# Ordering a weight load behind a row load, and moving weight splits by one or two steps

## The diff under test

Four edits. (1) The wait for the two early parts' rows moves ahead of the loads of expert 1's weights. (2) The second expert's eight pieces are split in steps 2, 3, 4, 5 (two), 6 and 7 (two) instead of one in each of steps 0 to 7. (3) The low quarters of the first expert go to attention tiles 21, 22 and 23 instead of 20, 21 (two) and 22, and the fourth to the stretch after the attention, ahead of the last group's routing. (4) The third row tile of part 2 is transposed inside the last early down chunk, behind its second tile, instead of after it.

```diff
--- before.py
+++ after.py
@@ -49,7 +49,8 @@
 ROWS_AT = {11: (0,), 16: (1,), 20: (2,)}
 FLAG_AT = 22
 FIRST_W_HIGH = {16: (0,), 18: (1,), 19: (2,), 20: (3,)}
-FIRST_W_LOW = {20: (0,), 21: (1, 2), 22: (3,)}
+FIRST_W_LOW = {21: (0,), 22: (1,), 23: (2,)}
+SECOND_W = {2: (0,), 3: (1,), 4: (2,), 5: (3, 4), 6: (5,), 7: (6, 7)}
 ROWS_WITHIN = 2
 EARLY = 2
 PACE = {(0, 0): 12, (0, 2): 13, (0, 4): 14, (1, 0): 17, (1, 2): 18, (1, 4): 19, (2, 0): 21, (2, 2): 22}
@@ -531,11 +532,11 @@
             load(0, 1)
             for q in range(LAST):
                 scatter(q, q)
+            for i in range(EARLY_PARTS):
+                pool.wait_ge(xg_in[i], 32)
             for j in range(2):
                 pool.wait_ge(first_split, 2 * j + 2)
                 load(1, j)
-            for i in range(EARLY_PARTS):
-                pool.wait_ge(xg_in[i], 32)
             scatter(LAST, LAST)
             for j in range(2):
                 pool.wait_ge(second_split, 4 * j + 4)
@@ -777,7 +778,8 @@
                 i, c = divmod(s, FK)
                 m_h_high(s)
                 if i == 0:
-                    second_w_high(c)
+                    for n in SECOND_W.get(c, ()):
+                        second_w_high(n)
                     if c == 2:
                         route_exp(LAST, LAST)
                     if 0 <= c - SECOND_ROWS_AT - 1 < M_TILES[1]:
@@ -1070,7 +1072,7 @@
                                   start=q == 0 and k == 0, stop=q == 2 and k == DK - 1)
                 done.then_inc(m_up, 1)
 
-            def m_down_chunk(s):
+            def m_down_chunk(s, rows_behind=None):
                 i, c = divmod(s, FK)
                 e, off, n = PARTS[i]
                 pe.wait_ge(m_hlo, s + 1)
@@ -1097,6 +1099,8 @@
                                       start=c == 0 and q == 0, stop=c == FK - 1 and q == 2)
                     if c == FK - 1:
                         done.then_inc(m_y_ps, 1)
+                    if j == rows_behind:
+                        m_rows(i + 1, 2)
                 if c != FK - 1:
                     done.then_inc(m_down, 1)
 
@@ -1225,8 +1229,8 @@
 
             for j in range(2):
                 m_rows(EARLY_PARTS, j)
-            m_down_chunk(EARLY_STEPS - 1)
-            for j in range(2, M_TILES[EARLY_PARTS]):
+            m_down_chunk(EARLY_STEPS - 1, rows_behind=1)
+            for j in range(3, M_TILES[EARLY_PARTS]):
                 m_rows(EARLY_PARTS, j)
             m_up_chunk(EARLY_STEPS)
             m_up_chunk(EARLY_STEPS + 1)
@@ -1565,17 +1569,16 @@
             keep_scores(NT - 1)
             for j in range(ROWS_WITHIN, M_TILES[0]):
                 m_x_low(0, j)
+            first_w_low(3)
             route_first(LAST, LAST)
             m_h_low(0)
-            second_w_low(0)
             route_second(LAST, LAST)
             m_h_low(1)
-            second_w_low(1)
             dve.wait_ge(rank_ps, 1)
             keep_ranks(LAST, LAST, pDX[0])
             route_places(LAST, LAST)
             m_h_low(2)
-            second_w_low(2)
+            second_w_low(0)
             route_rows(LAST, LAST)
 
             def one_token(i, t):
@@ -1633,7 +1636,8 @@
                 i, c = divmod(s, FK)
                 m_h_low(s)
                 if i == 0:
-                    second_w_low(c)
+                    for n in SECOND_W.get(c, ()):
+                        second_w_low(n)
                     if 0 <= c - SECOND_ROWS_AT - 1 < M_TILES[1]:
                         m_x_low(1, c - SECOND_ROWS_AT - 1)
                 elif c == 1:
```

## What the kernel has to compute

```python
def _attn_ref(q, k, v, f_logit):
    f = 1.0 / (1.0 + np.exp(-f_logit))
    for t in range(S):
        state = f[:, :, t, :, None] * state + np.einsum('bhd,bhe->bhde', k[:, :, t], v[:, :, t])
        y[:, :, t] = np.einsum('bhd,bhde->bhe', q[:, :, t], state)

def _moe_ref(x, w_gate, w_noise, noise, w1, w2):
    noisy_logits = x @ w_gate + np.log1p(np.exp(x @ w_noise)) * noise
    top2 = np.argpartition(-noisy_logits, 2, axis=1)[:, :2]
    ...
            h = np.maximum(x[mask] @ w1[e], 0.0)
            out[mask] += top2_w[mask, k, None] * (h @ w2[e])

def _moe2_ref(x, w_in, w_out):
    h = x @ w_in
    return ((h - np.tanh(h)) @ w_out)
```

## Where the time went without the edit

| what | value |
|---|---|
| median of 3 runs | 1042.61 us (1041.96 to 1043.16) |
| profiled execution, its time | 1041.8 us |
| its span | 1040.1 us |
| TensorE matmul busy | 1000.7 us (96%) |
| VectorE, ScalarE, GpSimd busy | 442.4, 340.7, 257.7 us |
| chain that ended last | PE 87%, DVE 7%, issue 2%, DMA 2% |

### Its profile

The page is one execution under the profiler, slowest core; times in us unless marked ns, Lnnn a source line. Parts: engine busy times, 40 slices in busy tenths (PEclk is TensorE's granted clock), DMA queues, the critical chain, the costliest instruction groups (busy, mean ns, idle before and its releaser), DMA issues.

```text
span 1040.1 us, 15250 instructions
## 1 busy us (share of the span) xinstructions
PE 1000.7 (96%) x6386; PEld 890.8 (86%) x6386; DVE 442.4 (43%) x876; ACT 340.7 (33%) x624; POOL 257.7 (25%) x158
## 2 busy tenths in 40 slices
PE   5999967999999999999999999999999999999998
PEld 4887756989999999999999998888888888888887
DVE  6899964523222222222222225634434344343332
ACT  6766622312222222211222215333333333333332
POOL 1004740600771432507070533301102001010000
PEclk9999986999999999999999999999999999999999
DMA  9998542351353241314133233101101011010000
GB/s 355 403 414 314 195 157 95 120 197 55 107 171 111 56 164 43 130 50 171 50 111 111 78 117 91 50 13 61 31 31 46 16 46 46 0 62 0 31 1 31
DMA packets 33483, 112.52 MB, mean 108 GB/s; under 512 B 4352, under 2 KB 17792, under 8 KB 28672
## 3 DMA queue, kind: packets, MB, share of 16 engines
q0 software_dynamic: 10032, 60.56, 16.5%
q1 hardware_dynamic: 23376, 50.91, 13.8%
HBM read 76.86 MB, written 34.60 MB: 107 GB/s over the span
## 4 chain that ended last, share of the span: by engine, by line
PE 87%; DVE 7%; issue 2%; DMA 2%; POOL 1%; ACT 1%; SPq 0%; DVEq 0%; ACTq 0%
PE bank L1069 21%; PE bank L1096 19%; PE bank L1121 19%; PE bank L1133 19%; PE bank L1049 2%; DVE am L1315 1%; PE bank L1092 1%; PE bank L1091 1%; DMA xg<-expert_rows 1%; PE bank L1007 1%; PE bank L953 1%; DVE ft L1271 1%; POOL expert_rows L519 1%; PE bank L1108 1%; DVE qk L1288 1%
## 5 line engine op out<-in xcount | busy, mean ns | idle before, releaser
L1512 DVE SCALAR_TENSOR_TENSOR g_lo<-bank,g_hi 128x384 fp32r<-128x384 f32 x128 | 71.3, 557 | 318.9 <-ACT g_hi L730 318.9
L1096 PE MATMUL bank<-slots,g_hi 128*128 128x384 f32 x768 | 196.2, 336 | 0.0
L1133 PE MATMUL bank<-g_hi,slots 128*128 128x512 f32 x576 | 192.7, 389 | 0.0
L730 ACT ACTIVATE g_hi<-bank 128x448 fp32r<-128x448 f32 (+1 forms) x128 | 66.3, 518 | 353.7 <-PE bank L1092 184.9
L1069 PE MATMUL bank<-dx_hi,slots 128*128 128x448 f32 (+1 forms) x768 | 172.1, 359 | 2.1 <-DVE dx_lo L1504 1.2
L1121 PE MATMUL bank<-dx_hi,slots 128*128 128x512 f32 x576 | 148.6, 393 | 0.6 <-DVE dx_lo L1707 0.6
L1069 PEld LDWEIGHTS bank<-dx_hi,slots 128*128 128x128 f32 x768 | 136.6, 189 | 8.7 <-DVE dx_lo L1504 1.4
L1096 PEld LDWEIGHTS bank<-slots,g_hi 128*128 128x128 f32 x768 | 139.4, 188 | 2.5 <-issue 0.3
L1096 PE MATMUL bank<-slots,g_lo 128*128 128x384 f32 x384 | 128.9, 336 | 0.0
L1133 PEld LDWEIGHTS bank<-g_hi,slots 128*128 128x128 f32 x576 | 108.1, 188 | 22.4
L1121 PEld LDWEIGHTS bank<-dx_hi,slots 128*128 128x128 f32 x576 | 106.5, 188 | 22.1 <-issue 0.9
(11 more groups left out here) (142 smaller groups left out, 1118.1 us busy)
## 6 DMA issues: line engine op xcount, KB each, us to landing
raw_w<-w_all POOLq DMA_DIRECT2D x20, 1536.0 KB, 6.9
qk<-qk_t SPq DMA_DIRECT2D x11, 1024.0 KB, 9.3
expert_rows<-raw_w POOLq DMA_DIRECT2D x6, 1536.0 KB, 10.6
xg<-expert_rows SPq DMA_DIRECT2D x16, 576.0 KB, 4.3
expert_outs<-d_out SPq DMA_DIRECT2D x48, 192.0 KB, 2.0
vt<-v_pad SPq DMA_DIRECT2D x12, 512.0 KB, 11.4
ft<-f_t SPq DMA_DIRECT2D x11, 512.0 KB, 7.7
out<-d_out SPq DMA_DIRECT2D x18, 256.0 KB, 2.1
```

Source lines behind the costliest of these rows:

```text
L730: nc.scalar.activation(g_hi[:, s % 2, 0:n], pDH[s % 2][:, 0:n], ACT.Relu).then_inc(m_hhi, 1)
L1096: done = mm(pD[j][:, 0:D], g_part[:, s % 2, first:first + P], w_part, start=c == 0 and q == 0, stop=c == FK - 1 and q == 2)
L1133: done = mm(pD[j][:, :], slots[:, at:at + P], g_part[:, s % 2, :], start=c == 0 and n == 0, stop=c == FC - 1 and n == 2)
L1512: done = vec.scalar_tensor_tensor(g_lo[:, s % 2, 0:whole], pDH[s % 2][:, 0:whole], 0.0, g_hi[:, s % 2, 0:whole].bitcast(F32), ALU.max, ALU ...
```

## Forecast, written ahead of the run

TensorE was taken to bound what follows, so the gain should reach the end nearly whole: 6.3 + 1.75 + 0.5 + 0.8 = 9.4 us saved, giving 1033.2 us, range 1029.5 to 1037.0.

## On the chip

The edit saved 0.73% of the run time.

The changed kernel took 1033.99 us (median of 4 runs, 1033.27 to 1035.16) against 1042.65 us before: 8.66 us faster, a ratio of 0.9927 with a 95% interval of 0.9913 to 0.9942. The profiled executions have spans of 1040.1 and 1032.8 us, 7.3 us apart; why that is less than 8.66 us is worked out further down.

What follows compares the result with a forecast made beforehand.

Steps and rivals of the forecast that it cites:

- The main cause: Between attention and first expert: the early row load, no longer behind two weight transfers, falls from 10.89 to about 4.6 us, saving 6.3 us.
- The wait for dx_lo: Last early down chunk: transposing the third row tile inside it removes most of a 1.17 us wait, say 0.8 us.
- The low quarter that left the tile of the row numbers: Third group's row-number tile: without this 1.75 us of VectorE work, the scatter and row load start 1.75 us sooner.
- The interference of quarters with the scatters: Scatters ahead of the row load: they may lose some interference from low quarters, about 0.5 us by estimate.
- The clock: TensorE's clock falls to half in the idle time before the first expert; no gain counted, 1 to 3 us more possible.
- What the change might have lost: Second expert: rows' own path makes the 10.89 us, late weights hold it up, about 1045 us; chance of slower 0.03.
- The fourth quarter: Ahead of last routing: 1.75 us added, two second-expert quarters leave; last scatter and first down chunk stay put relative to TensorE.
- The later splits: Steps 5 and 7: doubled second-expert quarters fit in VectorE's idle time; weights land well ahead of their first split.

## Review

### Why the prediction was right, and where two of its terms were not

**The main cause.** The kernel gained 8.66 us (1042.65 to 1033.99 us), most of it because the load of the early rows, on which TensorE waits between the attention and the first expert, no longer shares the 16 DMA engines with 3 MB of weights: it took 4.03 us instead of 10.89 us, 6.86 us less. With that reordering alone the kernel took 1034.88 us against 1042.26 us on the same chip. With one of the two weight transfers put back ahead of the rows, the load took 7.26 us and the kernel 1038.33 us. The prediction had 6.3 us for this term: it put the load at about 4.6 us, from the median row load of 4.3 us and both parts' bytes, but TensorE waits for the first part's rows alone (0.69 MB). The Trainium skill, "DMA: Bandwidth & Descriptors", section "Issuing engines are not separate DMA queues", says that transfers run on the same 16 engines and interleave whichever engine issued them; the trace agrees that they share the engines: rows issued by SyncE took 10.89 us beside weights that GpSimd issued, and 4.03 us without them.

**The wait for dx_lo** (the low part of the transposed rows) ahead of part 2 was to shrink by 0.8 us, with the third row tile transposed inside the last down chunk. It fell from 1.17 to 0.30 us, and the stage between the first up chunk and part 2 was 0.5 to 0.7 us shorter than in the kernel with the transposes put back behind the down chunk. This step held, slightly oversized.

**The low quarter that left the tile of the row numbers** was to start the third group's scatters 1.75 us sooner (a low quarter is VectorE's subtract of 1.75 us that writes the low part of a fourth of the first expert's weights). The start itself moves by 3 us from one execution to the next for reasons ahead of the change, so it is read against the masked scores of the same tile (`am`), which come ahead of the quarter in both kernels, at

```profile
129.01 1.28 DVE L1315 TENSOR_TENSOR am<-bank,cst 128x512 f32<-128x512 f32 x2
```

before and, changed,

```profile
130.18 1.27 DVE L1319 TENSOR_TENSOR am<-bank,cst 128x512 f32<-128x512 f32 x2
```

From there to the first scatter (136.22 and 136.54 us) it is 7.21 us before and 6.36 us after: 0.85 us. All traces agree: 7.19 to 7.21 us in the four executions with the quarter in this tile, 6.31 to 6.41 us in the ten without it. Without the quarter VectorE runs ahead and waits for TensorE instead (0.42 us for the products that update the state, 0.21 us for the routing scores, at 131.88 and 132.97 us), so the 1.75 us were not all on the path. This term was about twice too large.

**The interference of quarters with the scatters** was to fall, for 0.5 us. It rose: the third group's eight scatters with their landing took 15.20 us instead of 14.22 us, since the third quarter now stood beside the last scatter and stretched it from 0.97 to 2.35 us. With VectorE writing that quarter only after the scatters had landed, the figure is 13.80 us, with all three quarters behind them 11.48 us (and the kernel took 1030.36 us). The sign of this step was wrong. With the term above, 1.0 us lost and 0.85 us won, it left nothing of the 2.25 us that the sum had for the two. The times agree as far as they can: a kernel with only the reordering and the inner transposes took 1034.21 and 1035.47 us in its two measurements, the changed kernel 1033.99 and 1035.67 us in its own.

**The clock** was left out of the sum, with 1 to 3 us named as possible. From the rows to the first up chunk it was 8.52 us before and 7.31 us after, and this made up for part of the term that was wrong. But it isn't a fixed effect of the change: two executions of one and the same kernel gave 8.52 and 7.31 us. The changed kernel's ten executions show what it is worth: five with a mean granted clock of 0.985 or 0.986 took 1035.2 to 1036.0 us, five with 0.988 to 0.990 took 1033.3 to 1034.6 us, some 2 us less. Three of the four in the first measurement (1033.99 us) were of the second kind, two of the six in the second (1035.67 us, 6.2 us under the kernel before).

**The sum, and luck.** By the traces the terms that recur are -6.9 (row load), -0.6 (dx_lo), -0.85 (start) and +1.0 (scatters), in all -7.3 us against a forecast of -9.4 us. With the clock's -1.2 us the two profiled executions come to -8.5 us; their spans differ by 7.3 us only because the changed kernel's had reached the place of the change 1.2 us later (130.18 against 129.01 us). The measured gains, 8.66 and 6.2 us, lie on either side of 7.3. So the mechanism of the main term is right, and that the first measurement came within 0.8 us of the forecast is partly luck: two oversized or wrong terms were offset by the clock.

**What the change might have lost** was named too: weights that arrive late would hold up the second expert. They landed by 166.2 and 172.2 us, ahead of their first split at 173.25 us, and from part 2 to the end the kernels take 802.3 and 802.2 us. The fourth quarter, now ahead of the last routing, was to move neither the last group's scatters nor the first down chunk against TensorE. It held: that chunk begins 7.1 us after the first up chunk (7.0 before), and the scatters 8.0 us after the chunk (8.5 before).

**The later splits** were to cost and give nothing. With the second expert's pieces in their old steps the kernel took 1033.43 us against 1035.67 us on the same chip, and the stage in question 66.86 us against 66.96: no cost of the old places can be seen. They weren't needed for the reordering to pay.

What stays open: what decides in a given execution whether the clock comes back before or after the first up chunk, and why executions reach the stage of the change up to 3 us apart.

### What to carry to other kernels

Look for the small transfer that the chain of waits passes through, and for large ones issued just ahead of it: giving the small one a free path was worth nearly all of its excess time (6.9 us with two large ones in front, 3.2 us with one), and the large one had slack to wait. An elementwise operation moved off one critical engine can land beside an indirect DMA on another and stretch it, so the place it goes to has to be read as closely as the place it leaves. The best version here filled the idle times on purpose: VectorE's with the three quarters behind the scatter, TensorE's with products that keep the clock up, 1026.73 us where the changed kernel took 1035.67 us. To read a small shift from a trace, measure it from the last instruction that both kernels have ahead of the change: here that gave 0.85 us within 0.1 us in every trace, while the start times themselves were spread over 3 us.

### What the runs showed of the hardware

- A VectorE subtract with both inputs in SBUF holds up GpSimd's indirect DMA: the instruction takes 0.97 us alone and, if issued during the subtract, ends 0.84 to 0.85 us after it (2.10, 2.15 and 2.35 us long). With the subtracts elsewhere all eight took 0.97 us. It isn't the subtract as such: 128x1024 multiplies with both inputs in SBUF (1.2 us) held a scatter until 0.83 to 0.86 us after their end in all fourteen traces, and a 128x1024 scan of two SBUF inputs (2.28 us) until 0.77 to 0.78 us after it. A multiply with one input from PSUM had no effect. The Trainium skill, "SBUF — State Buffer", section "Who interferes with whom", says that a VectorE instruction with two SBUF inputs contends with a GpSimd instruction that reads SBUF; the traces agree for these scatters, whose row numbers lie in SBUF.
- TensorE's granted clock fell from 1.00 to 0.50 in waits for the rows of 3.9, 4.9, 7.9 and 10.6 us. Eight extra products in the wait of 7.9 us kept it at 1.00, and the work from the rows to the first up chunk then took 5.78 us instead of 7.31 or 8.52 us.
- A load of rows (0.69 MB, ahead of as much again) took 4.03 us by itself, 7.26 us with one weight transfer of 1,536 KB issued 1.6 us ahead of it from another engine, and 10.89 us with two.
